# Gated linear attention on one core: 64-token sub-blocks in a 128-token chunk, outputs by tokens, f in pairs of chunks

**Trace summary.** One profiled execution on the slowest core, in us unless ns is written; L12 is line 12 of the kernel. 1 busy time (PEld: TensorE's weight loads), 2 busy tenths in 40 slices (PEclk: granted clock), 3 DMA queues, 4 the chain that ended last, 5 costly groups with the idle time before them and its releaser, 6 DMA issues.

```text
span 453.2 us, 9787 instructions
## 1 busy us (share of the span) xinstructions
PE 416.8 (92%) x3594; PEld 356.5 (79%) x3594; DVE 318.7 (70%) x581; ACT 218.4 (48%) x439; POOL 84.4 (19%) x82
## 2 busy tenths in 40 slices
PE   1899989989989997898699999999999999999995
PEld 0677768767867773243589999999999999999995
DVE  4488767758878865424897787777787777778772
ACT  4356656655565522113554454454454455445441
POOL 4453544455445400000330000000000000000000
PEclk9999999999999996999799999999999999999999
DMA  8589999999999966994000020010001001001001
GB/s 174 113 215 207 246 225 244 259 248 260 238 247 227 248 206 239 345 373 159 1 0 1 0 71 1 1 69 0 0 20 49 0 0 69 0 0 71 0 1 69
DMA packets 122329, 55.49 MB, mean 122 GB/s; under 512 B 104384, under 2 KB 117696, under 8 KB 122304
## 3 DMA queue, kind: packets, MB, share of 16 engines
q1 hardware_dynamic: 122304, 55.15, 45.2%
HBM read 50.38 MB, written 4.72 MB: 122 GB/s over the span
## 4 chain that ended last, share of the span: by engine, by line
PE 67%; SPq 10%; DMA 7%; DVE 6%; issue 4%; ACT 2%; POOL 2%; DVEq 0%; POOLq 0%
PE bank L1080 15%; PE bank L1081 15%; PE bank L1082 14%; DMA decay<-row 6%; SPq L289 5%; SPq L309 3%; PE pair_bank L889 3%; PE bank L1059 2%; PE bank L1008 2%; PE pair_bank L1059 2%; DVE k_nat L601 2%; SPq L327 2%; DVE a_sb L628 1%; PE bank L965 1%; PE bank L913 1%
## 5 line engine op out<-in xcount | busy, mean ns | idle before, releaser
L1080 PE MATMUL bank<-w_hi,g_hi 128*128 128x384 f32 x384 | 130.5, 340 | 3.7 <-DVE g_lo L817 3.7
L1081 PE MATMUL bank<-w_lo,g_hi 128*128 128x384 f32 x384 | 130.0, 339 | 0.0
L1082 PE MATMUL bank<-w_hi,g_lo 128*128 128x384 f32 x384 | 129.3, 337 | 0.0
L807 DVE TENSOR_SCALAR g_e<-g_e 128x512 f32<-128x512 f32 x96 | 46.8, 488 | 45.0 <-ACT g_e L540 45.0
L1080 PEld LDWEIGHTS bank<-w_hi,g_hi 128*128 128x128 f32 x384 | 72.9, 190 | 5.8 <-issue 3.3
L1081 PEld LDWEIGHTS bank<-w_lo,g_hi 128*128 128x128 f32 x384 | 72.8, 190 | 3.9
L1082 PEld LDWEIGHTS bank<-w_hi,g_lo 128*128 128x128 f32 x384 | 72.8, 190 | 0.0
L817 DVE TENSOR_TENSOR g_lo<-g_sb,g_hi 128x512 fp32r<-128x512 f32 x96 | 65.5, 682 | 0.1
L544 ACT ACTIVATE g_hi<-g_sb 128x512 fp32r<-128x512 f32 x96 | 60.0, 625 | 4.6 <-DVE g_sb L812 4.6
L540 ACT ACTIVATE g_e<-bank 128x512 f32<-128x512 f32 x48 | 28.6, 598 | 55.3 <-PE bank L1059 55.3
L540 ACT ACTIVATE g_e<-pair_bank 128x512 f32<-128x512 f32 x48 | 28.7, 597 | 48.0 <-PE pair_bank L1059 48.0
(11 more groups left out here) (128 smaller groups left out, 545.2 us busy)
## 6 DMA issues: line engine op xcount, KB each, us to landing
w_sb<-in_moe_w_dram SPq DMA_DIRECT2D x24, 512.0 KB, 4.8
w_sb<-in_moe_w_dram SPq DMA_DIRECT2D x16, 384.0 KB, 5.6
w_sb<-in_moe_w_dram SPq DMA_DIRECT2D x4, 1536.0 KB, 9.1
f_ring<-in_f_logit_dram SPq DMA_DIRECT2D x24, 192.0 KB, 4.8
q_ring<-in_q_dram SPq DMA_DIRECT2D x24, 192.0 KB, 3.5
k_ring<-in_k_dram SPq DMA_DIRECT2D x24, 192.0 KB, 3.8
v_ring<-in_v_dram SPq DMA_DIRECT2D x24, 192.0 KB, 4.2
out_dram<-o_sb SPq DMA_DIRECT2D x6, 768.0 KB, 3.5
```

The lines of the kernel that those rows point to most:

```text
L807: dve.tensor_scalar(g_e[r][:], g_e[r][:], -1.0, 0.0, ALU.add, ALU.min).then_inc(low_done, 1)
L1080: pe.matmul(o, hi, w_hi[:, fc, :], start=fc == 0, stop=False)
L1081: pe.matmul(o, hi, w_lo[fc // (FC2 // 2)][:, fc % (FC2 // 2), :], start=False, stop=False)
L1082: last = pe.matmul(o, lo, w_hi[:, fc, :], start=False, stop=fc == FC2 - 1)
```

**Timings so far.**

| | before |
|---|---|
| median of 3 runs | 454.81 us (452.12 to 457.18) |
| the profiled execution's own time | 454.95 us |
| its span in the profile | 453.2 us |
| TensorE matmul busy | 416.8 us (92%) |
| TensorE weight load busy | 356.5 us (79%) |
| VectorE busy | 318.7 us (70%) |
| ScalarE busy | 218.4 us (48%) |
| GpSimd busy | 84.4 us (19%) |
| granted TensorE clock, mean | 0.984 |

**Reference program.**

```python
f = 1.0 / (1.0 + np.exp(-f_logit))            # q, k, v, f_logit: (4, 8, 768, 48), float32
for t in range(S):
    state = f[:, :, t, :, None] * state + np.einsum('bhd,bhe->bhde', k[:, :, t], v[:, :, t])
    y[:, :, t] = np.einsum('bhd,bhde->bhe', q[:, :, t], state)
x = y by tokens                                # (3072, 384)
logits = x @ phi                               # phi (384, 32)
d = softmax of logits over tokens; c = softmax of logits over slots
slot_out[e] = relu((d.T @ x)[e] @ w1[e]) @ w2[e]   # w1 (8, 384, 1024), w2 (8, 1024, 384)
x = c @ slot_out
h = x @ w_in; out = where(h > 0, h, exp(h) - 1) @ w_out    # w_in (384, 2048), w_out (2048, 384)
```

**Change tried.** Each chunk of 128 tokens is computed as two sub-blocks of 64. The state is formed in the middle of the chunk too (`middle`), the scores are two 64x64 blocks per head, and y is written with the tokens on the partitions, so it is copied straight into `x_sb` and turned once for the product with phi. f is loaded for two chunks at once with two neighbouring tokens on one partition, and its running sum is made from float32 operands with 64 rows each, in place of a high and a low part with 128 rows. The clamp of f moves from GpSimd to VectorE, the copy of the turned k from VectorE to ScalarE, the loop is unrolled, more is issued ahead, and w_in is loaded in one piece after attention, ahead of most of w2.

```diff
-    heads = {n: t.rearrange("b h (c p) d -> b c p h d", p=P) for n, t in
-             (("f", f_logit), ("q", q), ("k", k), ("v", v))}
+    heads = {n: t.rearrange("b h (c p) d -> b c p h d", p=P) for n, t in (("q", q), ("k", k), ("v", v))}
+    f_pairs = f_logit.rearrange("b h (m p j) d -> b m p h (j d)", p=P, j=2)
...
@@ sync: attention
-                    if c < KC:
-                        cols = bass.ds(b * (F2 // B), F2 // B)
-                        sp.dma_start(w_in_sb[:, c, cols], w_in_rows[:, c, cols]).then_inc(w_in_in, 16)
-                    elif c < KC + 2:
...
+            for n in range(N):
+                if n + 2 < N:
+                    if n >= 1:
+                        sp.wait_ge(y_done, n)
+                    load("v", n + 2)
+                sp.dma_start(w1_sb[:, n, :], w1_rows[n]).then_inc(w1_in, 16)
+                if n + 2 < N:
+                    turn_row(n + 2)
+                if n % 2 == 1 and (n + 3) // 2 + RING < NP:
+                    sp.wait_ge(sum_done, (n + 3) // 2 + 1)
+                    load_f((n + 3) // 2 + RING)
+                if n + 5 < N:
+                    sp.wait_ge(q_scaled, n + 3)
+                    load("q", n + 5)
+                    sp.wait_ge(k_scaled, n + 3)
+                    load("k", n + 5)
...
             for e in (2, 3):
                 sp.dma_start(w2_sb[e][:], w2_rows[e]).then_inc(w2_in[e], 16)
+            sp.dma_start(w_in_sb[:], w_in_rows).then_inc(w_in_in, 16)
             sp.wait_ge(parts_done, 1)
             for e in (4, 5):
...
@@ scalar: attention
             act.preload_act_table_set("natural_log_exp_and_others")
-            softplus(0, 0)
-            scales(0)
-            softplus(1, 1)
+            softplus(0)
+            softplus(1)
+            scales(0)
+            scales(1)
             keep_q(0)
...
@@ tensor: attention
-            def running_sum(n, slot):
-                pe.wait_ge(p_high, n + 1)
-                pe.matmul(ps_l, tri_r[:], p_hi[:], start=True, stop=False)
-                pe.wait_ge(p_low, n + 1)
-                pe.matmul(ps_l, tri_r[:], p_lo[slot][:],
-                          start=False, stop=True).then_inc(sum_done, 1)
+            def running_sum(m, j):
...
+                p = f_ring[m % RING][:].rearrange("p h (j d) -> p j h d", j=2)
+                for i in range(2):
+                    last = pe.matmul(ps_l[i].rearrange("p (h d) -> p h d", h=H), sub(later, i)[:, j, P * i:P * i + P],
+                                     sub(p, i)[:, j], start=j == 0, stop=j == 1)
...
-                        for h in range(H):
-                            pe.matmul(head(ps_y, h), head(state, h), head(q_t, h), start=h < 2, stop=False,
-                                      skip_group_check=True)
...
-                        for h in range(H):
-                            last = pe.matmul(head(ps_u, h), k_nat[c % 2][:, h, 0:D], values[:, h, :],
-                                             start=True, stop=True)
...
-                    for h in range(H):
-                        last = pe.matmul(head(ps_y, h), values[:, h, :], a_sb[:, HP * (h % 2) + h // 2, :],
-                                         start=(c == 0 and h < 2), stop=True, skip_group_check=True)
...
+            def updates(n):
+                pe.wait_ge(v_in[n % RING], 16 * (n // RING + 1))
+                for g in range(HP):
+                    for i in range(2 if n % C < C - 1 else 1):
+                        for r in range(2):
+                            h = 2 * g + r
+                            pe.matmul(par_rows(ps_u[i], r)[:, g, :], sub(k_nat[n % 2], i)[:, h, 0:D],
+                                      sub(ring["v"][n % RING], i)[:, h, :], start=True, stop=True)
+            def scores(n):
+                for g in range(HP):
+                    for i in range(2):
+                        cols = slice(SUB * i, SUB * i + SUB)
+                        for r in range(2):
+                            last = pe.matmul(sub(ps_a, i)[:, r, g, :], par_rows(k_t, r)[:, g, cols],
+                                             par_rows(q_t[n % 2], r)[:, g, cols], start=True, stop=True)
+                last.then_inc(a_done, 1)
+            def values(n):
...
+                            last = pe.matmul(sub(ps_y, i)[:, r, g, :], par_rows(q_t[n % 2], r)[:, g, cols],
+                                             par_rows(s, r)[:, g, :], start=g == 0, stop=False,
+                                             skip_group_check=True)
...
+                            last = pe.matmul(sub(ps_y, i)[:, r, g, :], sub(a_sb, i)[:, r, g, :],
+                                             sub(ring["v"][n % RING], i)[:, 2 * g + r, :],
+                                             start=c == 0 and i == 0 and g == 0, stop=True, skip_group_check=True)
+            def turn_x(n):
+                pe.wait_ge(x_kept, n + 1)
+                for i in range(KC):
+                    last = pe.transpose(ps_xt[:, i, :], x_sb[:, n, P * i:P * i + P], ident[:])
+                last.then_inc(xt_done, 1)
+            def logit(n):
+                pe.wait_ge(xt_kept, n + 1)
+                for i in range(KC):
+                    last = pe.matmul(ps_lg, xt_sb[:, i, :], phi_sb[:, i, :], start=i == 0, stop=i == KC - 1)
+                last.then_inc(lg_done, 1)
```

More of the change, by code:

```diff
@@ L102, in build @@
         w1_sb = place("w1_sb", [P, E * KC, F1], at=[w1a_at])
-        at = [att_at]
[L105 to L113, removed]
+        at = [w_in_at]
+        f_ring = [place(f"f_ring{i}", [P, H, 2 * D], at=at) for i in range(RING)]
+        fall = [place(f"fall{i}", [P, H, D], at=at) for i in range(2)]
+        rise = [place(f"rise{i}", [P, H, D], at=at) for i in range(2)]
+        row = place("row", [P, 2, D, HP], at=at)
+        later = place("later", [P, 2, 2 * P], at=at)
+        corner = place("corner", [P, P], at=at)
+        mask64 = place("mask64", [P, SUB], at=at)
+        assert at[0] <= x_at
+        at = [att_at]
+        ring = {n: [place(f"{n}_ring{i}", [P, H, D], at=at) for i in range(RING)] for n in "qkv"}
         q_nat = place("q_nat", [P, H, PAIR], at=at)
         k_nat = [place(f"k_nat{i}", [P, H, PAIR], at=at) for i in range(2)]
-        q_t = place("q_t", [P, HP, P], at=at)
+        q_t = [place(f"q_t{i}", [P, HP, P], at=at) for i in range(2)]
         k_t = place("k_t", [P, HP, P], at=at)
[L118 to L122, removed]
+        a_sb = place("a_sb", [P, 2, HP, SUB], at=at)
+        xt_sb = place("xt_sb", [P, KC, P], at=at)
+        state = [place(f"state{i}", [P, HP, D], at=at) for i in range(2)]
+        middle = place("middle", [P, HP, D], at=at)
         assert at[0] <= nc.sbuf_usable_end, at[0] - nc.sbuf_usable_end
@@ L186, in build @@
[L186 to L194, removed]
+        bank += [ctx.enter_context(nc.psum_tensor("bank4", [P, BANK], F32))[:]]
@@ L196, in sem @@
+        two = pair_bank[:].rearrange("p (r w) -> p r w", r=2)
+        ps_a = two[:, :, 0:HP * SUB].rearrange("p r (g t) -> p r g t", g=HP)
+        ps_u = [two[:, i, HP * SUB:HP * (SUB + D)].rearrange("p (g d) -> p g d", g=HP) for i in range(2)]
+        ps_y = xy_bank[:].rearrange("p (r w) -> p r w", r=2)[:, :, 0:HP * D].rearrange("p r (g d) -> p r g d", g=HP)
+        half = [bank[0], bank[1], pair_bank[:, 0:BANK], pair_bank[:, BANK:2 * BANK]]
         def sem(name):
             return ctx.enter_context(nc.semaphore(name))
-        f_in = [sem(f"f_in{i}") for i in range(RING["f"])]
@@ L201, in build @@
-        qk_in = [sem(f"qk_in{i}") for i in range(RING["q"])]
-        v_in = [sem(f"v_in{i}") for i in range(RING["v"])]
+        f_in = [sem(f"f_in{i}") for i in range(RING)]
+        q_in = [sem(f"q_in{i}") for i in range(RING)]
+        k_in = [sem(f"k_in{i}") for i in range(RING)]
+        v_in = [sem(f"v_in{i}") for i in range(RING)]
         phi_in, w1_in, w_in_in = sem("phi_in"), sem("w1_in"), sem("w_in_in")
@@ L295, in _, with load_f @@
[L295 to L306, removed]
+            def load_f(m):
+                sp.dma_start(f_ring[m % RING][:], f_pairs[m // (C // 2), m % (C // 2)]).then_inc(f_in[m % RING], 16)
@@ L307, in turn_row, with load @@
+            def load(name, n):
+                arrived = {"q": q_in, "k": k_in, "v": v_in}[name][n % RING]
+                sp.dma_start(ring[name][n % RING][:], heads[name][n // C, n % C]).then_inc(arrived, 16)
+            def turn_row(n):
                 sp.wait_ge(row_done, n + 1)
                 for par in range(2):
-                    sp.dma_start(decay[PAIR * par:PAIR * par + D, bass.ds(n, 1), :].rearrange("p a g -> p (a g)"),
-                                 row[P - 1:P, par]).then_inc(decay_in[c % 2], 16)
@@ L335, in _ @@
-            batches(sp, body)
+                    sp.dma_start(decay[PAIR * par:PAIR * par + D, n, :],
+                                 row[P - 1:P, par]).then_inc(decay_in[n % 2], 16)
+            load_f(0)
+            load("q", 0)
+            load("k", 0)
+            load_f(1)
```

(142 more changed lines are left out.)

382 lines of the change are left out of this document (125 added, 257 removed).

**Effect.** New time over old: 1.032, so slower.

The changed kernel takes 467.85 us (median of 4 runs, 466.8 to 472.5) against 454.14 us (452.12 to 457.18, 4 runs) before: the ratio is 1.032, with a 95% interval of 1.024 to 1.040. It is slower by about 14 us. It is the longest of the four executions, so some 4 us of the 17.6 us are more than the medians differ by.

The account below looks back on a forecast made before the run. The prediction took TensorE and the DMA engines to bind attention together, expected 6.0 us per chunk in place of 6.4, and summed 454.8 - 9 + 2 + 2 = about 450 us. It predicted 449 us, range 431 to 468 us.

Parts of the forecast that it names:

- The four products gain nothing, 28 ns per matmul: Attention's four products per head: 128 instructions at 28 ns, 3.6 us per chunk against 3.67 us in 64, no gain.
- the faster case that I had named: Attention's small matmuls: quadrants that truly overlap at 22 ns give 5.3 us per chunk, near 434 us.
- The slower case that I had named: Attention's small matmuls cost 31 to 35 ns as issue and weight loads bind; 6.8 us per chunk, 468 us.
- 0.4 us of idle time per chunk goes, as the row of decay leaves the path: Attention: about 0.4 us idle per chunk goes, as row of decay and low part of f leave the path.
- The DMA engines' relief: Attention's loads: f's packets are halved, so the DMA share falls by an eighth or so.
- The running sum costs 0.3 us more, turning y once saves as much: Attention, per chunk: the four-pass running sum costs about 0.3 us more, and turning y once saves as much.
- The start is 2 us longer: Start of the kernel: two softplus of pairs ahead of the first scales make it about 2 us longer.
- The late w_in costs 2 us: Expert stage: w_in's 3.1 MB make w_out come 8 us later, and ScalarE's copy at 210.56 us 2 us later.

**Why the prediction was wrong.**

The forecast was 449 us, 431 to 468 us, with faster as the likeliest; measured are 467.85 us, 3.2% slower. The time lies just inside the upper end, which stood there for another cause than the one that came.

**The main cause.** The new attention does its work in 5.5 us per chunk, 0.9 us less than before, and loses all of that to idle time of TensorE and to the half clock behind it (1.2 GHz in place of 2.4). In 23 chunks that would have taken 127.7 us it stood for 17.1 us and lost about 6 us more in 20.5 us at 1.2 GHz; the last chunk, 5.7 us long before, took 15.4, with 3.6 us of waiting for the program, 2.1 us for a flag that TensorE now reads earlier, and the half clock behind them. Two things make TensorE idle. One is its own program: written out, with 149 matmuls in a full chunk where 88 had been, it is fetched in packets of 16 KB about every 5 us, and TensorE waited 10.6 us for them, in eight gaps that no semaphore ends and that each end 2.2 to 3.2 us behind the start of such a packet. That was shown by two kernels with a fifth fewer matmuls for the same columns (one head's q and k serve for four heads, so their results are not the reference's). Unrolled, these gaps are gone and the time is 461.0 us; in a loop of 1,196 weight loads and matmuls no such packet moved for 78 us, no gap was over 0.9 us, the clock stayed full up to the last chunk, and the time is 455.5 us, as long as the kernel before, with the late w_in still in it. The other is the row of `decay` with its single buffer, whose round trip is as long as the shorter chunk: 9.8 us, which a second buffer cut to 1.0 us, and loading w1 behind attention and not during it to 1.4 us. The second buffer alone bought nothing (467.05 us): the program's gaps stayed (11.1 us) and the half clock came elsewhere. On top come 5 us for the late w_in and 2.7 us for the longer start. No run takes both waits away in a kernel with the reference's results, so what such a kernel would take is open.

**"The four products gain nothing, 28 ns per matmul."** Wrong, in the kernel's favour. I had stayed close to 31 ns, the kernel before's figure for 48 columns. The new ones took 15 ns (scores), 19 ns (the state's part, and about as much the state updates) and 29 ns (masked scores times v), 2.6 us together instead of the 3.6 us of my sum. That is close to the faster case that I had named, 22 ns each and 5.3 us per chunk, for which I gave 434 us (by the sum's own terms 432 us): the chunk came out so, at 5.5 us, and the time did not. The slower case that I had named, 31 to 35 ns each, gave 468 us, and the time came out there by luck, not by that cause: a figure that fits is no evidence for its mechanism.

**"0.4 us of idle time per chunk goes, as the row of decay leaves the path."** This is the step that failed. The idle time that I had counted did go, but it had hung on other things than the row: the kernel before waited 5.3 us for the masked scores, 1.6 us for the low part of f and 1.5 us for the scaled k, the kernel after not once over 0.3 us for any of them. In their place came new waits, 9.8 us for the row and 7.3 us of others up to the last chunk, and on the chain of work that ended last the row's transfer has 5% of the span where it had 6%: it did not leave the path. The row was issued further ahead, but with one buffer its copy still waited for the transfer before, a cycle of 4 us of transfer, 1 us of copy and the place in SyncE's order. At 6.4 us per chunk, in the kernel before, TensorE had no wait for it over 0.3 us; at 5.5 us it became a bound of its own. I had counted idle time as gone because the order had changed, and not worked out the cycle at the new pace.

**What the sum left out.** The diff says that the loop is unrolled and the instruction count goes up; I had no term for fetching the program (10.6 us), nor for the clock. The page of the kernel before has a row for it, the instruction queue with 16 packets; none of them started between 51.2 and 141.2 us, while TensorE repeated its loop.

**The DMA engines' relief.** Right in direction: over stretches of 30 us the share was 0.95 to 1.03 and is 0.80 to 0.96. But it was worth nothing by itself: the kernel before with w_in taken out of its attention began its last chunk 0.7 us earlier.

**"The running sum costs 0.3 us more, turning y once saves as much."** The running sum takes 0.85 us where it took 0.36, so 0.5 us more. Turning y and its product with phi take 0.48 + 0.80 us where 0.53 + 0.36 us and 0.14 to 0.27 us stood in the chain before, so nothing is saved. The product with phi is the dear part: six matmuls with 128 columns of weights at 133 ns each, where eight with 32 took 45 ns each.

**"The start is 2 us longer."** Right: 2.7 us. **"The late w_in costs 2 us."** The mechanism was right and was seen in the chain, w_out's transfer and then ScalarE's split of it; the size was off, 4.7 us in the trace and 4.8 us when done alone. I had left out VectorE's low part (1.76 us), which also stands ahead of that engine's copy of the turned slot outputs.

The Trainium skill's page "Runtime: NRT & Kernel Launch", section "Instruction fetch mechanics", says that an engine's program is streamed in blocks of 16 KiB, which is mostly hidden, and that TensorE's store holds 2,048 instructions. The traces agree on the blocks, and the loops of up to 1,460 weight loads and matmuls that stayed in fit with the size; on the hiding they agree for the kernel before with TensorE's loop unrolled (24 packets, no gap over 0.3 us inside a group), and not for the kernel after, where 10.6 us were to be seen. The same section says that a taken jump outside a window of two pages forces a fetch. Here the loops of 1,196 and 1,460 are longer than two such blocks, which the section puts at 256 instructions each, and moved no packet in their later turns; only the one of 1,724, of all the matmuls of the kernel after rolled up, went on moving packets and stood for 5.2 us at each jump (498.0 us in all), so the measurement decides.

**What to carry to other kernels.**

When a change makes the period of a pipelined loop shorter, go through every single-buffered round trip (copy, transfer, its place in a queue) and set it beside the new period, not beside the old one. Before unrolling, or cutting matmuls into smaller ones, count instructions per microsecond on TensorE and see in the trace when the instruction queue moves packets: gaps inside one group of matmuls that end "issue" are likely a wait for the program if they end at the same distance behind such a packet. Read the clock together with the gaps, as gaps of 1.3 to 5.2 us were here followed by 3.4 to 27.3 us at half clock, and removing one of several kinds of gap may change nothing.

**What the runs showed of the hardware.**

- A loop of 1,460 weight loads and matmuls on TensorE (plus waits) ran its later turns without an instruction packet; one of 1,724 stood for 5.2 us at each jump back.
- Matmuls on quarters of the array (48 or 64 rows, 64 columns of weights, 64 moving columns) came at 15 ns each in groups of 32, those with 128 moving columns on halves at 63 to 68 ns in groups of 16. The Trainium skill's page "TensorE: Matmul & The Clock Gate", section "Back-to-back issue gap", has a floor of about 25 ns for up to 64 columns; these groups went below it.
- With 1.3 us and 1.4 us of idle time within 5 us TensorE's clock went to 0.50 for 6.8 us; with one of 4.6 us, for 13.7 us; with the 5.2 us of the long loop, once for 20.5 us, though TensorE was busy for 16 of the 17 us behind it. Each time it fell before the idle time had ended. The same page, section "HAM oscillation — how this bites in real kernels", tells of idle waits between bursts of matmuls that throw the clock back to 1.2 GHz each time; the traces agree for these three, while gaps of 0.6 us at 76.3 us and 1.1 us at 82.3 us left it at 2.4 GHz.
